# State's decay moved from TensorE to VectorE, the first routing begun with 21 of 24 tiles, the first gathered tiles turned singly

## The chip, the cores and the metric

The kernel runs on one core of one Trainium2 chip. The metric is the device time of one execution in microseconds, the median of several runs.

## The reference

Three stages follow each other. The sizes are B=4 batches, H=8 heads, S=768 steps, D=48; then N=3072 tokens of 384 values, E=8 experts with 1024 hidden values and room for N/E = 384 tokens each; then a layer of width 768.

```python
for t in range(S):                                   # recurrence
    cur = einsum('bhd,bhe->bhde', u[None] * k[:, :, t], v[:, :, t])
    y[:, :, t] = einsum('bhd,bhde->bhe', r[:, :, t], state + cur)
    state = w[None, :, :, None] * state + einsum('bhd,bhe->bhde', k[:, :, t], v[:, :, t])
# routing: all (token, expert) scores x @ w_gate in falling order; a token takes the
# first expert that still has room
out[mask_e] = maximum(x[mask_e] @ w1[e], 0) @ w2[e]  # for each expert e
h = maximum(maximum(x @ m1, x @ m2), x @ m3)         # last layer, all tokens
return h @ m_out
```

## The kernel before

**Recurrence.** Time is cut into 6 chunks of 128 steps; with 4 batches that makes NU = 24 units, and unit `u` belongs to batch `u % 4`. Within a unit the steps are handled at once: r and k are scaled by powers of the decay (`scale`, VectorE), TensorE forms `scores`, VectorE masks them (`mask`), and `values` sums the masked scores times v and r times the batch's state as it was after the previous chunk. The state is kept in `blocks`, a copy per batch. `grow` computes the next state in PSUM: eight products of `fade` (a diagonal matrix of the decay over 128 steps) with `blocks`, and on top of them eight products of scaled k with v. ScalarE copies the sum back to `blocks` (`block_state`). The units of the first chunk have no old state and skip the `fade` products; the last four units don't grow. The current step's own term is made by GpSimd (`products`: k scaled by `npow`, then r times k; `dot_v`) with TensorE's `dots` between, and added by VectorE in `finish`, which gives a row tile of x. TensorE turns it (`turn`), ScalarE copies the turned tile to `xts`, and TensorE multiplies it with the gate's weights (`gate`); ScalarE copies the logits.

The engines run orders written out by hand, one round per unit: TensorE scores, grow, dots, gate, values, turn; VectorE scale, finish, mask; GpSimd products, dot_v; ScalarE block copies, dots, logits, the store of x and the copy to `xts`. Units are loaded by SP's queue into eight buffers, each load once its buffer is free, and after the last of them the four matrices of the last layer (`given_m`). They are split into a high part (ScalarE, `hi_m`) and a low part (VectorE, `lo_m`, twelve slices), which VectorE and ScalarE do between other things from unit 18 on.

**First routing.** One expert's tokens are found by a search for the score threshold, digit by digit: `begin` makes each token's best score, choice and integer key; then six rounds of a comparison (`above`, VectorE), a count over all 24 tiles (TensorE), `reach` and `flag` (VectorE), the digit (TensorE). A subtraction `lo_m` stands behind each comparison. Then the tokens' places are summed and two one-hot products (`one_row`, `one_tile`) give the list of ids. For the first expert all of this is exposed; later routings run inside the expert before.

**Experts.** GpSimd gathers the tokens' rows (three tiles of 128) with indirect DMAs; TensorE transposes them (`turned`), ScalarE and VectorE split them, and TensorE does three products for each one in full precision. Between the stages TensorE runs products that only keep it busy (`keep_warm`).

## Time and profile before

| | us |
|---|---|
| median of three runs | 719.68 (717.58 to 720.1) |
| the profiled execution | 718.56, its span 716.8 |
| TensorE busy | 669.3, 93% of the span |
| VectorE busy | 450.9, 63% |
| ScalarE busy | 203.1, 28% |
| GpSimd busy | 169.8, 24% |
| mean granted TensorE clock | 0.966 of full |

The busy shares are means over stages with different limits: the recurrence, the first routing, and the eight experts with the last layer, in which TensorE works without a break. The span is that of the profiled execution; the device time holds some 1.8 us more.

### The profile page before, as it was taken

What the parts mean: (1) busy time and instruction counts of PE and PEld (TensorE: products, weight loads), DVE (VectorE), ACT (ScalarE), POOL (GpSimd) and SP (SyncE); (2) the same over time, 40 slices, a digit from 0 to 9 for tenths busy, and PEclk for the clock granted to TensorE, in tenths of its full rate; (3) what the DMA queues carried; (4) which work ended last, traced back from release to release, by engine and by line L of the source; (5) the groups of instructions that cost most, each with busy time, mean ns of one, the idle gap of its engine ahead of it and who ended that gap; (6) DMA issues with size and microseconds to landing.
All of it is one profiled execution on the core that took longest, in us unless ns stands there. A gap on an engine that the chain in (4) does not pass through costs nothing.

```text
span 716.8 us, 16281 instructions
## 1 busy us (share of the span) xinstructions
PE 669.3 (93%) x6415; PEld 641.5 (89%) x6415; DVE 450.9 (63%) x1098; ACT 203.1 (28%) x420; POOL 169.8 (24%) x185
## 2 busy tenths in 40 slices
PE   6889999745999999999999999999999999999995
PEld 5779989635899999999999999999999999999995
DVE  7736655786856876686768577756876683362230
ACT  5212224402312411331152115212411341152121
POOL 6957775403003101110111022002101131011001
PEclk9999998857999999999999999999999999999998
DMA  8987784105005001400410041005001314000000
GB/s 204 252 234 216 198 278 175 47 1 190 19 1 210 34 2 54 156 33 0 157 51 33 0 179 41 22 0 208 33 0 62 147 52 191 0 1 34 1 1 33
DMA packets 18049, 63.65 MB, mean 89 GB/s; under 512 B 3280, under 2 KB 7120, under 8 KB 15952
## 3 DMA queue, kind: packets, MB, share of 16 engines
q0 software_dynamic: 5376, 34.61, 13.1%
q1 hardware_dynamic: 9168, 23.61, 12.1%
q10 hardware_dynamic: 3456, 4.72, 1.9%
q8 instruction: 37, 0.61, 0.4%
q14 instruction: 12, 0.10, 0.0%
HBM read 53.49 MB, written 9.44 MB: 88 GB/s over the span
## 4 chain that ended last, share of the span: by engine, by line
PE 89%; DVE 6%; issue 2%; POOL 1%; DMA 1%; ACT 0%; POOLq 0%; SPq 0%; DVEq 0%
PE bank L1144 24%; PE bank L1146 23%; PE bank L1145 23%; PE bank L989 4%; PE bank L1013 3%; PE bank L1007 2%; PE bank L1049 1%; PE bank L1058 1%; PE bank L1108 1%; PE bank L1068 1%; PE bank L1032 1%; PE bank L1140 1%; PE bank L1036 1%; DVE above L733 1%; DVE above L728 1%
## 5 line engine op out<-in xcount | busy, mean ns | idle before, releaser
L414 POOL DMA_INDIRECT raw<-in_w,w_row x16 | 17.6, 1098 | 235.0 <-issue 129.8
L450 POOL DMA_INDIRECT out<-ot,idsc x24 | 26.8, 1115 | 190.5 <-ACT ot L585 188.0
L1144 PE MATMUL bank<-hh,w2h 128*128 128x384 f32 x192 | 66.6, 347 | 1.4 <-DVE w2l L961 1.4
L1144 PE MATMUL bank<-xh,w1h 128*128 128x384 f32 x192 | 67.8, 353 | 0.0
L1146 PE MATMUL bank<-xh,w1l 128*128 128x384 f32 x192 | 64.7, 337 | 0.0
L1146 PE MATMUL bank<-hh,w2l 128*128 128x384 f32 x192 | 64.5, 336 | 0.0
L1145 PE MATMUL bank<-xl,w1h 128*128 128x384 f32 x192 | 64.5, 336 | 0.0
L1145 PE MATMUL bank<-hl,w2h 128*128 128x384 f32 x192 | 64.4, 336 | 0.0
L894 DVE TENSOR_TENSOR hl<-tmp_c,hh 128x384 fp32r<-128x384 f32 x48 | 26.8, 558 | 56.9 <-ACT hh L570 56.9
L567 ACT ACTIVATE tmp_a<-bank 128x384 f32<-128x384 f32 x48 | 23.6, 492 | 130.2 <-PE bank L1146 130.2
L557 ACT ACTIVATE hh<-bank 128x384 fp32r<-128x384 f32 x64 | 31.5, 493 | 77.0 <-PE bank L1146 76.9
L1144 PE MATMUL bank<-xh,m0h 128*128 128x384 f32 x144 | 49.8, 346 | 0.0
L1144 PE MATMUL bank<-moh,hh 128*128 128x384 f32 x144 | 48.7, 338 | 0.0
L1144 PE MATMUL bank<-xh,m2h 128*128 128x384 f32 x144 | 48.7, 338 | 0.0
L1144 PE MATMUL bank<-xh,m1h 128*128 128x384 f32 x144 | 48.6, 338 | 0.0
L1146 PE MATMUL bank<-xh,m0l 128*128 128x384 f32 x144 | 48.3, 335 | 0.0
L1145 PE MATMUL bank<-xl,m0h 128*128 128x384 f32 x144 | 48.3, 335 | 0.0
L1146 PE MATMUL bank<-xh,m2l 128*128 128x384 f32 x144 | 48.2, 335 | 0.0
L1146 PE MATMUL bank<-xh,m1l 128*128 128x384 f32 x144 | 48.1, 334 | 0.0
L1145 PE MATMUL bank<-mol,hh 128*128 128x384 f32 x144 | 48.1, 334 | 0.0
L1146 PE MATMUL bank<-moh,hl 128*128 128x384 f32 x144 | 48.1, 334 | 0.0
L1145 PE MATMUL bank<-xl,m2h 128*128 128x384 f32 x144 | 48.1, 334 | 0.0
(182 smaller groups left out, 1714.4 us busy)
## 6 DMA issues: line engine op xcount, KB each, us to landing
rk<-in_rk SPq DMA_DIRECT2D x48, 192.0 KB, 3.7
kv<-in_kv SPq DMA_DIRECT2D x24, 384.0 KB, 5.1
x_rows<-ysb ACTq DMA_DIRECT2D x24, 192.0 KB, 3.5
given_m<-in_m SPq DMA_DIRECT2D x3, 1152.0 KB, 10.9
given_m<-in_m_out SPq DMA_DIRECT2D x1, 1152.0 KB, 16.1
out<-ot,idsc POOLq DMA_INDIRECT x24, 2.6
xg<-x_rows,idg POOLq DMA_INDIRECT x21, 3.1
raw<-in_w,w_row POOLq DMA_INDIRECT x16, 7.8
```

Source lines behind the costliest of these rows:

```text
L414: g.indirect_dma_start(out=raw[i][:], out_offset=None, in_=(w1_d, w2_d)[i], in_offset=bass.IndirectOffsetOnAxis(ap=w_row[:, 0:1], axis=0), ...
L450: g.indirect_dma_start(out=out_d, out_offset=bass.IndirectOffsetOnAxis(ap=idsc[:, j:j + 1], axis=0), in_=ot[:, j, :], in_offset=None, boun ...
L557: a.activation(hh[:, f, :], bank[:, f % BANKS, 0:CAP], ACT.Relu).then_inc(s_hi, 1)
L567: a.activation(tmp_a[f % 2][:], bank[:, i % BANKS, 0:CAP], ACT.Copy).then_inc(s_br0, 1)
L728: inner.inc(v.tensor_tensor(thresholds(m)[:, tiles], left[:, tiles], level[:, tiles], ALU.is_ge))
L894: v.tensor_tensor(hl[:, f, :], tmp_c[f % 2][:], hh[:, f, :].bitcast(F32), ALU.subtract).then_inc(s_lo, 1)
L989: mm = pe.matmul(bank[:, par, n * P:(n + 1) * P], rk[u % Q][rows, 1, n, :], rk[u % Q][rows, 0, n, :], start=True, stop=True)
L1007: pe.matmul(bank[ts, 2 + b % 2, pair], rk[q][:, 0, n, ts], blocks[:, b, n, :, :], start=True, stop=False, skip_group_check=True)
L1013: mm = pe.matmul(bank[ts, 2 + b % 2, h * D:(h + 1) * D], att[b % 2][:, par, n, ts], kv[q][:, 1, h, :], start=first_chunk, stop=first_chunk ...
L1144: pe.matmul(out, wh_, ah, start=first, stop=False)
L1145: pe.matmul(out, wh_, al, start=False, stop=False)
L1146: return pe.matmul(out, wl_, ah, start=False, stop=last)
```

## The change

VectorE keeps the state in SBUF (`state`, cleared by GpSimd at the start) and after each unit computes state = decay x state + the unit's sum from PSUM, four instructions, one per pair of heads (`update`). `grow` holds only the products of k with v; they now write 64 rows and read 64 weight columns. ScalarE copies from `state` to `blocks`; `fade` is gone. `xts` has two buffers.

The beginning of the first routing is cut in two (`begin_first`): tiles 0 to 20 when their logits are there, the last three behind them; TensorE counts the first 21 before the last gate. The subtractions `lo_m` are spread anew: two in the loop, one before and one behind the second part, five behind the digits, two behind the lists, one in expert 0. `hi_m` slices 8 to 11 come after ScalarE's loop. `one_tile` is made by one instruction for every routing; in the first routing `one_row` is made in two halves, and TensorE starts its products on the first. Each of the first three gathers signals on its own, and TensorE transposes each tile as it comes.

```diff
+EARLY = NU - 3
+        state = at("state", [ROWS, B, NP, D], F32, (place[0] + 63) // 64 * 64)
-        xts = sb("xts", [P, KX, P])
+        xts = [sb(f"xts{i}", [P, KX, P]) for i in range(2)]
             g.memset(ones16[:], 1.0).then_inc(s_set, 1)
+            g.memset(state[:], 0.0).then_inc(s_set, 1)
             g.memset(blocks[:], 0.0).then_inc(s_set, 1)
...
-                                         bounds_check=N - 1, oob_is_err=False).then_inc(s_gath, 16)
+                                         bounds_check=N - 1, oob_is_err=False).then_inc(s_tile[j], 16)
...
-                act.wait_ge(s_gate, u)
-                a.copy(xts[:].rearrange("p k t -> p (k t)"), bank[:, TURNED(u), 0:X]).then_inc(s_xt, 1)
+                if u >= 2:
+                    act.wait_ge(s_gate, u - 1)
+                a.copy(xts[u % 2][:].rearrange("p k t -> p (k t)"), bank[:, TURNED(u), 0:X]).then_inc(s_xt, 1)
...
-                    a.activation(fade[rows_, n, :], ident[rows_, 64 * par:64 * par + D], ACT.Relu,
-                                 scale=powers[rows_, 7, 0, n:n + 1]).then_inc(s_fade, 1)
...
+            def update(u):
+                b = u % B
+                dve.wait_ge(s_stps, u + 1)
+                if u >= B:
+                    dve.wait_ge(s_block, 2 * (u - B) + 2)
+                for n in range(NP):
+                    ins = v.scalar_tensor_tensor(out=state[:, b, n, :], in0=state[:, b, n, :],
+                                                 scalar=powers[:, 7, 0, n:n + 1],
+                                                 in1=bank[:, 4 + 2 * (b % 2), n * D:(n + 1) * D],
+                                                 op0=ALU.mult, op1=ALU.add)
+                ins.then_inc(s_state, 1)
...
+            def begin_first(inner, part_):
+                tiles = (slice(0, EARLY), slice(EARLY, NU))[part_]
+                many = tiles.stop - tiles.start
+                m = DIGITS[0][1]
+                dve.wait_ge(s_logit, tiles.stop)
...
             for n in range(NU + 2):
...
                 if n < NU:
                     mask(n)
+                if 1 <= n < NU - B + 1:
+                    update(n - 1)
...
-                if n >= NU - 2:
+                if NU - 2 <= n < NU:
                     lo_m(n - (NU - 2))
+                if n == NU:
...
+                    begin_first(phase0, 0)
...
-            phase0 = begin(0)
-            lo_m(6)
+            lo_m(2)
+            begin_first(phase0, 1)
+            lo_m(3)
...
-                    lo_m(7 + n)
+                    lo_m(4 + n)
+            lo_m(9)
+            lo_m(10)
...
                 if u >= 2:
-                    pe.wait_ge(s_block, u * 2 - 2)
+                    pe.wait_ge(s_state, u - 1)
...
-                        pe.matmul(bank[64 * par:64 * par + D, where, n * D:(n + 1) * D], fade[:, n, :],
-                                  blocks[:, b, n, par, :], start=n == 0, stop=False, skip_group_check=True)
...
-                    mm = pe.matmul(bank[64 * par:64 * par + D, where, n * D:(n + 1) * D], kv[q][:, 0, h, :], kv[q][:, 1, h, :],
-                                   start=first_chunk, stop=True, skip_group_check=True)
+                    mm = pe.matmul(bank[64 * par:64 * par + 64, where, n * D:(n + 1) * D], flat[:, h * D:h * D + 64],
+                                   kv[q][:, 1, h, :], start=True, stop=True, skip_group_check=True)
...
+                if n == NU + 1:
+                    turn(n - 2)
                 if n >= 3:
                     gate(n - 3)
+                if n == NU + 1:
+                    pe.wait_ge(s_dotc, NU)
+                    pe.wait_ge(s_dve, FIRST_MARK["start"] + FIRST_MARK[("above", 0, 0)])
+                    count_first(0, EARLY)
...
-            pe.wait_ge(s_gath, 16 * CT)
-            for k in range(KX):
-                turned(0, k)
+            for j in range(CT):
+                pe.wait_ge(s_tile[j], 16)
+                for k in range(KX):
+                    mm = pe.transpose(bank[:, (T0 + k) % BANKS, j * P:(j + 1) * P], xg[:, j, k * P:(k + 1) * P], ident[:])
+                    if j == CT - 1:
+                        mm.then_inc(s_tfill, 1)
```

## Rows read from the trace of the kernel before

**Rows 1.** Windows: busy us of each engine, granted clock, DMA share, GB/s.
```profile
20.00:33.00 13.00, 12.19 (x307) 10.89 (x301) 9.56 (x13) 3.84 (x14) 13.00 (x12) 1.00 1.02 257
48.00:96.00 48.00, 48.00 (x1270) 44.61 (x1268) 29.66 (x40) 13.33 (x50) 35.33 (x28) 1.00 0.75 207
101.40:116.00 14.60, 13.00 (x255) 11.88 (x254) 5.96 (x9) 4.24 (x12) 6.77 (x7) 0.77 0.91 345
```

**Rows 2.** Chain that ended last, one unit's round: start, us on the chain.
```profile
72.48 1.09 PE bank L989 x16
73.57 0.49 PE bank L1032 x16
74.07 0.36 PE bank L1036 x16
...
75.42 0.22 PE bank L1013 x8
...
77.31 1.09 PE bank L989 x16
```

**Rows 3.** The same chain in a round without fade products.
```profile
24.12 0.49 PE bank L1036 x16
```

**Rows 4.** Groups of VectorE instructions by form: busy us, mean ns.
```profile
L646 DVE TENSOR_TENSOR ysb<-bank,dotv 128x384 f32<-128x384 f32 x24 | 13.4, 557 | 30.6 <-PE bank L1013 26.2 <-POOL dotv L398 4.4
...
L773 DVE SCALAR_TENSOR_TENSOR taken<-low,bank,open 128x24 f32<-128x24 f32 x7 | 1.7, 249 | 7.3 <-PE bank L1115 7.3
```

**Rows 5.** The chain in the first routing.
```profile
162.77 0.15 DVE mine_p L820
```

**Rows 6.** Timeline, the first routing's start: start us, us, engine, line.
```profile
139.34 0.17 ACT L477 COPY logit<-bank 128x8 f32<-128x8 f32 x1 [0.62 <-PE bank L1068]
139.54 0.35 DVE L695 TENSOR_REDUCE best<-logit 128x24 f32<-128x192 f32 x1
...
140.79 1.02 DVE L728 TENSOR_TENSOR above<-key,base 128x384 bf16<-128x384 uint16 x2
...
141.73 0.95 DVE L661 TENSOR_TENSOR m2l<-given_m,m2h 128x768 fp32r<-128x768 f32 x1
142.60 0.15 DVE L757 TENSOR_TENSOR reach<-bank,needc 32x8 f32<-32x8 f32 x1
```

**Rows 7.** Timeline, the first lists.
```profile
165.01 0.95 DVE L835 TENSOR_TENSOR one_row<-cols,row_i 128x768 bf16<-128x768 bf16 x1
...
166.02 0.82 PE L1129 MATMUL bank<-one_tile,one_row 128*32 128x24 bf16 x24 [3.27 <-DVE one_row L835]
```

**Rows 8.** Timeline, the first gathers and their transposes.
```profile
169.96 1.01 POOL L427 DMA_INDIRECT xg<-x_rows,ids  x1 [0.30 <-issue]
...
171.27 1.45 POOL L427 DMA_INDIRECT xg<-x_rows,ids  x1 [0.30 <-issue]
...
174.81 1.20 PE L1140 MATMUL bank<-ident,xg 128*128 128x128 f32 x9 [3.10 <-DMA xg<-x_rows,ids]
...
175.85 1.47 PE L980 MATMUL bank<-ident 128*128 128x128 f32 x12
```

**Rows 9.** Timeline, the first microseconds.
```profile
4.39 1.37 POOL L364 MEMSET blocks<- 128x1536 f32 x1
...
5.16 0.64 DVE L623 COPY rkpow<-powers 128x4 f32<-128x4 f32 x1
```

**Rows 10.** Groups of GpSimd instructions, 20 to 33 us: busy us, mean ns.
```profile
L398 POOL TENSOR_TENSOR dotv<-kv,dot 128x384 f32<-128x384 f32 x4 | 6.3, 1564 | 0.0
L392 POOL TENSOR_TENSOR prod<-rk 128x512 f32<-128x512 f32 x4 | 6.0, 1512 | 0.0
L388 POOL TENSOR_TENSOR kv<-kv,npow 128x384 f32<-128x384 f32 x4 | 4.0, 998 | 0.0
```

**Rows 11.** Timeline of TensorE, 33 to 37.3 us; in brackets the idle time before.
```profile
36.92 0.47 PE L1068 MATMUL bank<-wg,xts 128*64 128x8 f32 x9 [3.32 <-issue]
```

**Rows 12.** DMA queues, 33 to 36.9 us: packets, MB, share of 16 engines.
```profile
q8 instruction: 1, 0.02, 2.1%
```

More of the change, by code:

```diff
@@ L286, in build @@
         s_gath = sem("rows_gathered")
+        s_tile = [sem(f"first_rows_gathered{i}") for i in range(CT)]
         s_tfill = sem("rows_turned")
@@ L488, in block_state @@
                     rows = slice(64 * par, 64 * par + D)
-                    act.wait_ge(s_stps, u + 1)
+                    act.wait_ge(s_state, u + 1)
                     act.wait_ge(s_yps, u + 1)
-                    a.copy(blocks[rows, b, :, par, :],
-                           bank[rows, 4 + 2 * (b % 2), 0:NP * D].rearrange("p (n d) -> p n d", d=D)).then_inc(s_block, 1)
+                    a.copy(blocks[rows, b, :, par, :], state[rows, b, :, :]).then_inc(s_block, 1)
             flat = lambda t: t[:].rearrange("p k f -> p (k f)")
@@ L534, in _ @@
                 for s_ in range(2 * (n - 18), 2 * (n - 18) + 2):
-                    if 0 <= s_ < 12:
+                    if 0 <= s_ < 8:
                         hi_m(*divmod(s_, 3))
+            for s_ in range(8, 12):
+                hi_m(*divmod(s_, 3))
             def hi_w1(e, k):
@@ L703, in begin @@
                 compare(inner, 0)
-                if not (isinstance(ph, int) and ph == 0):
-                    assert inner.n == BEGIN_OPS, inner.n
-                return inner
+                assert inner.n == BEGIN_OPS, inner.n
             def resume(ph, marks):
@@ L830, in after_before @@
                                            tile_i[:].unsqueeze(2).broadcast_to([P, NU, LT]), ALU.is_equal))
-                inner.inc(v.tensor_tensor(one_tile[:, :, 0:LT], in_tile[:],
-                                          mine_p[:].unsqueeze(2).broadcast_to([P, NU, LT]), ALU.mult))
-                inner.inc(v.tensor_tensor(one_tile[:, :, LT:2 * LT], in_tile[:],
-                                          mine_u[:].unsqueeze(2).broadcast_to([P, NU, LT]), ALU.mult))
-                inner.inc(v.tensor_tensor(one_row[:], cols16[:, 0:LR].unsqueeze(1).broadcast_to([P, NU, LR]),
-                                          row_i[:].unsqueeze(2).broadcast_to([P, NU, LR]), ALU.is_equal))
-                inner.mark("tiles")
+                inner.inc(v.tensor_tensor(one_tile[:].rearrange("p t (two l) -> p t two l", two=2),
+                                          in_tile[:].unsqueeze(2).broadcast_to([P, NU, 2, LT]),
+                                          mine_pu[:].unsqueeze(3).broadcast_to([P, NU, 2, LT]), ALU.mult))
+                if inner.marks is FIRST_MARK:
+                    cuts = (slice(0, NU // 2), slice(NU // 2, NU))
+                else:
+                    cuts = (slice(0, NU),)
+                for i, tiles in enumerate(cuts):
+                    many = tiles.stop - tiles.start
+                    inner.inc(v.tensor_tensor(one_row[:, tiles], cols16[:, 0:LR].unsqueeze(1).broadcast_to([P, many, LR]),
+                                              row_i[:, tiles].unsqueeze(2).broadcast_to([P, many, LR]), ALU.is_equal))
+                    inner.mark(("tiles", i))
             def after_tiles(inner, ph):
@@ L925, in expert @@
                 for f in range(KG):
+                    if first and f == 2:
+                        lo_m(11)
                     s_ = B0_SLOT + 3 * f
@@ L1067, in gate, with count_first @@
                         ts = slice(64 * half, 64 * half + 64)
-                        mm = pe.matmul(bank[ts, TURNED(u), X:X + E], xts[:, k, ts], wg[:, k, :], start=(k == 0),
+                        mm = pe.matmul(bank[ts, TURNED(u), X:X + E], xts[u % 2][:, k, ts], wg[:, k, :], start=(k == 0),
                                        stop=(k == KX - 1))
                 mm.then_inc(s_gate, 1)
+            def count_first(t0, t1):
+                for t in range(t0, t1):
+                    mm = pe.matmul(bank[0:DIGITS[0][1], R, C_COUNT:C_COUNT + E], thresholds(DIGITS[0][1])[:, t],
+                                   choice[:, t, :], start=(t == 0), stop=(t == NU - 1), skip_group_check=True)
+                return mm
             pe.wait_ge(s_ident, 1)
@@ L1125, in sums @@
                 else:
-                    pe.wait_ge(s_dve, value("tiles"))
                     tp = 1 if first else TP
                     for t in range(0, NU, tp):
+                        if t == 0 or first and t == NU // 2:
+                            pe.wait_ge(s_dve, value(("tiles", t // (NU // 2))))
                         mm = pe.matmul(bank[0:tp * LR, R, C_IDS:C_IDS + tp * 2 * LT], one_row[:, t:t + tp, :],
@@ L1132, in sums @@
                 mm.then_inc(s_cnt, 1)
-            for slot_ in sorted(PLAN):
+            pe.wait_ge(s_dve, FIRST_MARK["start"] + FIRST_MARK[("above", 1, 0)])
+            count_first(EARLY, NU).then_inc(s_cnt, 1)
+            for slot_ in sorted(PLAN)[1:]:
                 sums(0, *PLAN[slot_], marks=FIRST_MARK)
```

62 lines of the change are left out of this document (28 added, 34 removed).

## The prediction

> **What bounds the kernel now.** I read the windows first, because a share of the whole span mixes three stages: 24 recurrence units up to about 135 us, the first routing up to about 168 us, and eight experts to the end. The experts are solid TensorE work that the change leaves as it is, so only the first 177 us are at stake. From 48 to 96 us TensorE is busy for 48.00 of 48.00 us at full clock, while VectorE has 29.66, ScalarE 13.33, GpSimd 35.33 and DMA a share of 0.75 [rows 1]. A busy TensorE may still be waiting inside, so the chain comes next: one unit's round, from scores to scores, is 77.31 - 72.48 = 4.83 us, and every piece of it is TensorE work on TensorE [rows 2]. In this stage a matmul removed is time removed. In the first routing it is the other way round: TensorE waits and VectorE's dependent steps set the pace.
>
> **The loop.** Each of the units 4 to 19 loses the eight `fade` products. In the chain they hold 0.49 us, and the `kv` products behind them 0.36 [rows 2]. A round without `fade` shows that the first products after the scores pay a start of their own: there the `kv` products hold 0.49 [rows 3]. So removal alone gives 0.49 + 0.36 - 0.49 = 0.36 us. But the new `kv` products load 64 weight columns instead of 48. The nearest form, 64 weight columns and 48 moving ones, takes 0.22 us for 8, or 27.5 ns, against 0.36 / 16 = 22.5 ns [rows 2]; 16 of them cost 0.08 more. Net 0.28 us a round; bounds are 0.36, if width costs nothing, and 0.25, a guess at a somewhat worse overlap. Of the 16 rounds I count 14: the first two end in long stops (below) where TensorE waits for something else. 14 x 0.28 = 3.9 us.
>
> **What takes its place.** VectorE gets four fused multiply-adds of 128x48 a unit, one operand in PSUM. That form isn't in the trace. One with a PSUM scalar and 24 elements takes 249 ns, a PSUM add of 384 elements 557 ns [rows 4], which puts 48 elements at 0.27 us, 1.08 for four end to end. From below, a small independent operation with a pointer scalar advances the chain by 0.15 us [rows 5], 0.6 for four. They are independent, but the accumulator is read from PSUM; I take 0.8. VectorE's round is then 29.66 x 4.83 / 48 = 2.98 plus 0.8, or 3.8 us of the new 4.55: hidden, with 0.7 to spare. Behind `update` in VectorE's queue stand the next `scale` and `finish`; `finish` feeds a transpose that comes a whole round later. TensorE's `grow` now waits for the update two units back, and the state's copy for `values` has four units of time. ScalarE's copies stay two a unit, from SBUF; its eight `fade` activations go, and nothing waited for them. `xts` has two buffers, so a copy no longer waits for the gate before it; that wait isn't in the chain, so it gives nothing. Loads are triggered by freed buffers and so move up with TensorE: 207 GB/s becomes about 220, below the 257 that 20 to 33 us show at a share of 1.02 [rows 1].
>
> **The first routing.** Its start waits for the last logits, copied at 139.34 + 0.17 = 139.51. Their road (last `finish`, transpose, gate) is reordered, and the counts of 21 tiles are put ahead of the last gate, but transposing earlier saves what they cost: nothing, 0.2 either way. Part 0 of the beginning runs in the gap in which VectorE waits for the last `values`, with the shared weights' subtractions moved out of it. Before, from 139.54 on, `best`, the keys, a comparison of all tiles (1.02) and a subtraction (0.95) lie ahead of `reach` at 142.60 [rows 6]. After, three tiles take about 0.2 for each of three dependent steps, 0.2 for 96 comparisons and 0.25 for the rest, ending near 140.55; the subtraction left there takes 0.87 more, so `reach` comes near 141.4. Gain 1.25 us (0.9 to 1.6). The later digits keep one subtraction each. At the lists, `one_row` in halves lets TensorE do 12 of its 24 products under the second half: 0.82 / 2 = 0.41 saved, 0.08 paid for one more instruction [rows 7], and joining the two `one_tile` products gives some 0.1. Together 0.45.
>
> **The first tiles.** Nine transposes start when the last gather lands, at 174.81; twelve warming ones follow at 175.85 [rows 8]. With two tiles turned earlier, three transposes remain. The copies to `xh` need the first of them: 0.35 us earlier; TensorE itself is free 0.6 earlier. Expert 0's second half then hangs on VectorE, so I take 0.4 (0 to 0.6).
>
> **What it costs.** Two subtractions (1.7 us) now run right after the ids, while GpSimd issues the gathers. An issue beside VectorE's weight subtraction took 1.45 us against 1.01 alone [rows 8]; one or two such collisions cost 0.4 to 0.9, none 0. I take 0.4. By the Trainium skill (SBUF — State Buffer, Who interferes with whom) a tensor_tensor does not hold up descriptor generation, which it marks as inferred; by it this term would be 0 and the sum 0.4 lower. The slower issue speaks against it, but it was also the third in a row.
>
> At the start GpSimd clears `state`, half the size of `blocks`, whose clearing took 1.37 us [rows 9]: 0.69 more. VectorE's copy of four elements at 5.16 took 0.64 us and ended at 5.80, as that clearing ended at 5.76 [rows 9]. So VectorE stood still behind GpSimd, on the road to the first scores. With `state` ahead the copy meets the longer clearing 0.69 later. The same section of that page of the Trainium skill says that a copy in a two-port mode and a GpSimd instruction shut each other out for the whole instruction; by that the full 0.69 is due. The trace agrees with the blocking; no run yet shows whether the delay reaches the end. Up to 33 us GpSimd is busy all the time and hands a delay on, but the stop at 33 us can swallow it. Between 0 and 0.69 I take 0.35.
>
> **The sum.** 3.9 + 1.25 + 0.45 + 0.4 - 0.4 - 0.35 = 5.25 us. The profiled execution took 718.56 us (span 716.8), so 713.3. The runs shown are 717.58, 719.68 and 720.1; with the profiled one their middle is 719.1, 0.55 above it. I move the forecast by 0.5: 713.8 us.
>
> **Rivals.**
> *The loop does not follow TensorE.* GpSimd's three operations cost 1.56 + 1.51 + 1.00 = 4.07 us a unit where VectorE works densely beside it, busy 13.00 of 13.00 us [rows 1, 10]. If `update` delays them by its own 0.8 us, the round is 4.87 and the 3.9 us are gone: 717.7. Against it: from 48 to 96 us GpSimd has a quarter of its time free [rows 1].
>
> *The long stops fall elsewhere.* At 33.6 us TensorE stops in the middle of a gate for 3.32 us, with no semaphore there, and goes on at 36.92 [rows 11]. In that stop one packet of 0.02 MB of the instruction queue is under way among saturated loads [rows 12]: I read it as code arriving late. A like stop comes later, when the shared weights load, and TensorE's clock falls after it: the two rounds from 101.40 to 116.00 take 14.6 us instead of 9.66, at a mean granted clock of 0.77, part of them at the lower level of 1.2 GHz [rows 1]. Shorter code moves the places. If that late stop misses the weights' burst, 4.9 us more are saved: 708.9. If another round is caught as badly, 4.9 are lost: 718.7. The Trainium skill (Runtime: NRT & Kernel Launch, Instruction fetch mechanics) calls crossing from one code block to the next mostly hidden. The stop at 33.6 us differs from that, and the measurement decides.
>
> *Slower: VectorE becomes the bound.* Its round is 2.98 us plus four times c. From c = 0.46 it passes 4.83 and the loop is slower than now. To end over 3.6 us slower it must also eat the other 1.35: (3.6 + 1.35) / 16 = 0.31 a round, or c = 0.54 us. The dearest small PSUM operation in the rows is half that. At c = 0.6 the loop loses 0.55 x 16 = 8.8, net 7.4: 726.5.
>
> *The routing does not begin earlier.* If the last logits come later by what the 21 tiles' counts take, the 1.25 goes: 715.1, inside the forecast's range.
>
> **How the numbers follow.** 0.5% is 3.6 us, about what a measurement of this kernel can tell: 716.1 and below is faster, 723.3 and above slower. The forecast has 0.58, with a range of its own of 711 to 716.3. The loop not following has 0.12 (717.7), a stop less 0.12 (708.9), a stop more 0.12 (718.7), VectorE as bound 0.06. Faster: 0.58 + 0.12 = 0.70. Same: 0.12 + 0.12 = 0.24. Slower: 0.06. The range takes in the stops of either kind: 708.6 to 718.8.
>
> **What would show it.** Right: rounds of 4.5 to 4.6 us, solid TensorE, between 48 and 90 us; updates of 0.6 to 1.1 us a unit; `reach` 1 to 1.5 us nearer to the last logits; transposes of the first two tiles before the last lands; VectorE's copy near 5.2 us longer by 0.7. Wrong: TensorE waiting for `state` or for GpSimd within rounds, or stops of TensorE without a releaser that differ in number or length from now. The last is likeliest to spoil it: the stops are worth as much as the gain.

## The result, and the profile after

The changed kernel takes 710.86 us (median of 4 runs, 709.9 to 713.73) against 719.05 for the kernel before beside it (4 runs, 717.58 to 720.1): a ratio of 0.9905, 95% interval 0.9883 to 0.9927. The profiled execution takes 711.27 us, its span 709.5, which is 7.3 less than before. The forecast was 713.8. A run more than 1.5% above the fastest of its kernel counts as slow and is left out; that is one run each of two kernels below.

The windows of the kernel after, for the last two stretches of [rows 1]: busy us of each engine, granted clock, DMA share, GB/s.

```profile
48.00:96.00 48.00, 47.32 (x1160) 43.77 (x1158) 38.06 (x84) 15.32 (x52) 40.76 (x32) 1.00 0.79 218
...
101.00:116.00 15.00, 13.02 (x301) 11.67 (x299) 9.98 (x21) 7.58 (x17) 10.36 (x9) 1.00 0.84 317
```

From 48 to 96 us VectorE has 38.06 us of work where it had 29.66, and TensorE still sets the pace: the 0.68 us in which it isn't busy are one stop, from 50.42 to 51.09 us. The late stretch, where the clock's mean was 0.77, now keeps 1.00. One round on the chain that ended last, to lay beside [rows 2]:

```profile
70.50 1.09 PE bank L1020 x16
71.59 0.60 PE bank L1060 x16
72.19 0.43 PE bank L1073 x16
72.62 0.35 PE bank L1092 x12
...
75.07 0.97 PE bank L1020 x13
```

The round is 4.57 us, all of it TensorE work, where it was 4.83. The `kv` products (L1060) hold 0.60 us; without `fade` but 48 columns wide they held 0.49 [rows 3]. What pays for this is in the groups of VectorE and of GpSimd from 48 to 96 us:

```profile
L666 DVE SCALAR_TENSOR_TENSOR state<-state,powers,bank 128x48 f32<-128x48 f32 x42 | 8.2, 256 | 0.0
```
```profile
L390 POOL TENSOR_TENSOR kv<-kv,npow 128x384 f32<-128x384 f32 x10 | 19.8, 1978 | 0.0
L394 POOL TENSOR_TENSOR prod<-rk 128x512 f32<-128x512 f32 x11 | 14.0, 1274 | 0.0
L400 POOL TENSOR_TENSOR dotv<-kv,dot 128x384 f32<-128x384 f32 x11 | 9.1, 829 | 7.2 <-ACT dot L507 7.2
```

The first stop in the loop, on the chain, and the two late ones, in TensorE's timeline (in brackets the idle time before). "issue" and "<-issue" mean that no semaphore released the engine:

```profile
31.89 1.09 PE bank L1020 x16
...
34.59 0.09 PE bank L1044 x3
34.68 2.78 issue
```
```profile
104.55 0.27 PE L1020 MATMUL bank<-rk 64*128 64x128 f32 x1 [0.91 <-issue]
...
111.00 0.32 PE L1060 MATMUL bank<-kv 128*64 128x48 f32 x3 [1.07 <-issue]
```

The stops are still there, at other instructions than in [rows 11]. The start of the first routing, for [rows 6]:

```profile
132.90 0.17 ACT L478 COPY logit<-bank 128x8 f32<-128x8 f32 x1 [0.91 <-PE bank L1092]
...
133.10 0.18 DVE L679 TENSOR_REDUCE best<-logit 128x3 f32<-128x24 f32 x1 [2.41 <-ACT logit L478]
...
133.81 0.26 DVE L685 TENSOR_TENSOR above<-key,base 128x96 bf16<-128x96 uint16 x1
...
134.12 0.95 DVE L657 TENSOR_TENSOR m1l<-given_m,m1h 128x768 fp32r<-128x768 f32 x1
134.99 0.15 DVE L778 TENSOR_TENSOR reach<-bank,needc 32x8 f32<-32x8 f32 x1
```

`reach` comes 2.09 us behind the last logits instead of 3.26. The first gathers, for [rows 8], and the first microseconds, for [rows 9]:

```profile
159.85 1.84 DVE L657 TENSOR_TENSOR mol<-given_m,moh 128x768 fp32r<-128x768 f32 x2
...
160.70 1.01 POOL L429 DMA_INDIRECT xg<-x_rows,ids  x1 [4.84 <-DVE ids L877]
...
162.02 1.01 POOL L429 DMA_INDIRECT xg<-x_rows,ids  x1 [0.30 <-issue]
...
163.03 3.50 DVE L986 TENSOR_TENSOR w1l<-raw,w1h 128x1024 fp32r<-128x1024 f32 x3 [1.34 <-ACT w1h L536]
...
163.33 1.81 POOL L429 DMA_INDIRECT xg<-x_rows,ids  x1 [0.30 <-issue]
...
165.11 0.55 PE L1279 MATMUL bank<-ident,xg 128*128 128x128 f32 x3 [0.69 <-DMA xg<-x_rows,ids]
...
167.26 0.55 PE L1279 MATMUL bank<-ident,xg 128*128 128x128 f32 x3 [1.60 <-DMA xg<-x_rows,ids]
...
167.63 1.26 ACT L548 ACTIVATE xh<-bank 128x384 fp32r<-128x384 f32 x3 [2.73 <-PE bank L1279]
```
```profile
4.38 0.73 POOL L365 MEMSET state<- 128x768 f32 x1
...
5.07 1.37 POOL L366 MEMSET blocks<- 128x1536 f32 x1
...
5.15 1.31 DVE L619 COPY rkpow<-powers 128x4 f32<-128x4 f32 x1
```

Where the 7.3 us of the two profiled spans come from, read as differences of the same marks on the two chains. "Solid" is a round without a stop; rounds are counted from 0, so unit 5's is round 5.

| stretch | before | after | gain |
|---|---|---|---|
| to the scores of round 5 | 31.11 | 31.89 | -0.78 |
| rounds 5 to 20, solid part (16 rounds) | 4.83 each | 4.58 each | 4.05 |
| rounds 5 to 7, above solid | 7.55 | 6.54 | 1.0 |
| rounds 18 to 20, above solid | 4.94 | 2.51 | 2.43 |
| scores of round 21 to the last logits | 18.43 | 18.68 | -0.25 |
| last logits to `reach` | 3.26 | 2.09 | 1.17 |
| `reach` to the end of the ids | 25.16 | 24.83 | 0.33 |
| ids to the last tile's transposes | 7.05 | 7.44 | -0.39 |
| those to expert 0's first matmul | 2.27 | 1.61 | 0.66 |
| that matmul to the end | 539.7 | 540.6 | -0.9 |

So 3.43 of the 7.3 us are stops with the slow clock behind them, which the sum of the prediction had at nothing.

The table compares one profile with one. Three kernels below run the same code in TensorE's loop (late clearing, late shared weights, old turning): their rounds 5 to 7 stand 5.4 to 6.7 us above solid, and the kernel before gave 6.69 in a second profile with nothing changed up to there (its shared weights spread later on). So the 1.0 us in rounds 5 to 7 is no more than what profiles of the same code differ by. In rounds 18 to 20 two of the three, loaded like the changed kernel, stand 1.28 and 2.06 us above solid.

### The profile page after: what moved, and what is told of

Read it like the earlier page. It is cut to its first block, busy times and chain, and to the rows that moved or that the text cites. A ratio compares the mean times of both kernels' runs of the same rounds, so it can differ in the third digit from the quotient of the medians.

```text
span 709.5 us, 15855 instructions
## 1 busy us (share of the span) xinstructions
PE 667.0 (94%) x6159; PEld 638.6 (90%) x6159; DVE 466.7 (66%) x1177; ACT 203.8 (29%) x412; POOL 173.8 (24%) x186
## 4 chain that ended last, share of the span: by engine, by line
PE 89%; DVE 6%; issue 2%; POOL 1%; DMA 1%; ACT 0%; POOLq 0%; SPq 0%; ACTq 0%; DVEq 0%
PE bank L1183 25%; PE bank L1185 23%; PE bank L1184 23%; PE bank L1020 4%; PE bank L1044 3%; PE bank L1038 2%; PE bank L1060 2%; PE bank L1082 2%; PE bank L1073 1%; PE bank L1092 1%; PE bank L1144 1%; PE bank L1179 1%; DVE above L754 1%; DMA xg<-x_rows,ids 1%; DVE above L749 0%
## 5 line engine op out<-in xcount | busy, mean ns | idle before, releaser
L1184 PE MATMUL bank<-xl,m1h 128*128 128x384 f32 x144 | 48.2, 335 | 0.0
```

The costliest lines, as they stand in the source:

```text
L1184: pe.matmul(out, wh_, al, start=False, stop=False)
```

## The experiments

The theory after this result: the solid rounds and the earlier routing are the change's own gain, some 5 us; the rest is where TensorE's code blocks end and what loads are under way when they do. Rivals: the stops are a fixed cost of a block's end; or the gain belongs to the routing alone.

**Code moved, work kept.** In front of the loop stand 16 or 32 matmuls of two columns, which nothing reads. The first two kernels are the changed one, the third is the kernel before.

```
+            for _ in range(16):     # 32 in the second and the third
+                pe.matmul(bank[0:32, 7, 0:2], ident[:, 0:32], ident[:, 0:2], start=True, stop=True)
```

> The changed kernel with 16 tiny matmuls (64 instructions) more on TensorE at the start, where TensorE waits anyway. Theory: TensorE's stops without a releaser stand at fixed places of its code, every 256 instructions, and come when that code lands late behind data transfers. Then each stop moves 64 instructions (32 pairs of weight load and matmul) up in the program: the one that stood 67 pairs after the start of round 5's scores comes after 35, in the dots; the ones at 15 pairs into round 19 and 29 into round 20 move into the end of round 18 and to about 110 pairs into round 19. Their length may change; time within 4 us of 710.9. Rival: the stops belong to data that arrive late, and stay at the same instructions; time the same within 0.5 us.

> The same with 32 tiny matmuls (128 instructions). Theory: the first stop comes 3 pairs after the start of round 5's scores, the others 64 pairs earlier in the program than in the changed kernel; time within 4 us of 710.9, not necessarily the same as with 64. Rival: same places, same time.

> The kernel before with the same 128 instructions more. Theory: its stop of 3.3 us after 67 pairs from round 5's scores moves to 3 pairs after their start, and the stop behind round 18's grow moves 64 pairs up into round 17; what the late stop costs (4.9 us with the slow clock behind it) changes, so that the time may differ from 719 by up to 5 us with no work changed. Rival: nothing moves, 719 within 0.5 us.

Measured: 0.9936 (0.9912 to 0.9961), 0.9941 (0.9922 to 0.996), and for the padded kernel before 1.0074 (1.0045 to 1.0104), all against the kernel before on the same chip. TensorE's timeline of the first, then of the second:

```profile
41.56 0.70 PE L1092 MATMUL bank<-wg,xts 128*64 128x8 f32 x9 [2.79 <-issue]
```
```profile
34.30 0.94 PE L1020 MATMUL bank<-rk 64*128 64x128 f32 x12 [0.48 <-issue]
...
43.46 0.81 PE L1060 MATMUL bank<-kv 128*64 128x48 f32 x14 [3.40 <-issue]
```

A round's matmuls run scores 16, `kv` 16, `uw` 16, gate 12, values 48, transposes 3, which makes 111. In the changed kernel and in the three kernels with the same loop code, the stops stand after 67 matmuls of round 5, 81 of round 6, 96 of round 7, 15 of round 19 and 29 of round 20: not each time at all of these places, nor with the same length (0.68 and 2.14 us at the third), but at no others. With the short padding they stand after 51 of round 6, 95 of round 18 and 109 of round 19, which is 30 or 31 places earlier; with the long one after 4 of round 5, 18 of round 6 and 63 of round 18, 63 places earlier each time. A tiny matmul is two weight loads and two matmuls in the trace (TensorE has 6159 matmuls in the changed kernel, 6191 with the short padding, 6223 with the long one), so the padding puts 32 and 64 matmuls in front. Stops follow the place in the code and not the work. Which place gets the long stop is another matter: in all three kernels it was expected in round 5 and came at the next place, in round 6; in round 5 the short padding left 0.2 us above solid, the long one a stop of 0.48.

What a stop waits for is in the packed traces as well. The instruction queue carries packets of 16384 bytes. In the fourteen profiles TensorE has 40 stops of 0.4 us and more without a releaser between 30 and 126 us, and each ends 1.2 to 1.8 us after the end of such a packet. Four of them:

| kernel | stop, us | the packet, us |
|---|---|---|
| before | 33.60 to 36.92 | 34.03 to 35.36 |
| changed | 34.68 to 37.46 | 34.83 to 36.07 |
| changed | 103.64 to 104.55 | 102.14 to 103.12 |
| short padding | 38.77 to 41.56 | 38.72 to 40.08 |

In the changed kernel's solid rounds such packets start 4.4 to 5.9 us apart, around the shared weights' loads 9.04 us (93.10 and 102.14). So a stop is code that arrives late. In the second trace the two stops lie 125 matmuls apart. By the Trainium skill (Runtime: NRT & Kernel Launch, Instruction fetch mechanics) code comes in blocks of 16 KiB, 256 instructions, which would be 128 pairs of weight load and matmul; the packets' size agrees with that and the spacing nearly. That crossing a block is mostly hidden, as the Trainium skill says there, does not hold here at 2.79 and 3.40 us.

The price of the place is large: the kernel before, with the same work and the tiny matmuls, lost 0.74%, 3.8 us between the medians, while its first scores come only 0.55 us later (10.10 against 9.55). In its profile rounds 8 to 17 take 50.11 us instead of 48.33 and rounds 18 to 20 20.36 instead of 19.43.

**The clearing of `state` put behind everything else that GpSimd sets up.**

```
-            g.memset(state[:], 0.0).then_inc(s_set, 1)
             g.memset(blocks[:], 0.0).then_inc(s_set, 1)
 ...
             g.memset(ones[:], 1.0).then_inc(s_set, 1)
+            g.memset(state[:], 0.0).then_inc(s_set, 1)
```

> The changed kernel with GpSimd's clearing of state put last among its constants. Theory: VectorE's copy near 5.15 us ends with the clearing of blocks at 5.8 instead of 6.5, the first scores come 0.7 us earlier (9.55 instead of 10.22), and as GpSimd sets the pace up to 33 us, round 5 also starts 0.7 us earlier; whether the end gains 0.7 or 0 depends on the first stop: if the code's arrival is timed by TensorE's own progress, 0.7; if by the loads that were queued long before, near 0. Rival to both: the copy is long for another reason, and nothing changes.

Measured: 712.48 us (708.59 to 714.17, 9 runs), ratio 0.9905 (0.9878 to 0.9933), the changed kernel's own. VectorE's copy of four elements takes 0.63 us again and the first scores come at 9.54. But the third `scale` then waits for its loads, and TensorE's clock falls (timeline, then windows of this kernel):

```profile
15.79 1.39 DVE L613 TENSOR_TENSOR rk<-rk,rkpow 128x1024 f32<-128x1024 f32 x1 [1.77 <-DMA kv<-in_kv]
```
```profile
12.00:20.00 8.00, 6.04 (x84) 5.60 (x84) 6.01 (x10) 0.32 (x2) 8.00 (x6) 0.64 0.97 217
20.00:33.00 13.00, 13.00 (x230) 11.88 (x230) 9.91 (x20) 3.40 (x11) 9.79 (x8) 0.70 1.01 250
```

The 0.7 us at the start are real, and getting them back does not reach the end: the loads set the pace there, at a DMA share of 0.97 to 1.01, and round 5 begins at 34.83 us instead of 31.89.

**The decay back on TensorE.** With it the `kv` products are 48 columns wide again and the clearing of `state` is gone; everything else of the change is kept.

```
-                if 1 <= n < NU - B + 1:
-                    update(n - 1)
...
+                        pe.matmul(bank[64 * par:64 * par + D, where, n * D:(n + 1) * D], fade[:, n, :],
+                                  blocks[:, b, n, par, :], start=n == 0, stop=False, skip_group_check=True)
```

> The changed kernel with the decay given back to TensorE (eight fade products a round, kv products 48 wide, no updates on VectorE, no clearing of state at the start); the earlier routing, the first tiles one by one and the second xts buffer stay. Theory (the loop follows TensorE, the earlier routing is worth about 1.2 us, the rest of the gain is where the stops fall): rounds 8 to 17 return from 4.58 to 4.83 us, first scores from 10.22 to about 9.55; loop without stops +3.5, start -0.7; the two late stops stand elsewhere, since TensorE's code a round is longer again, and may cost 0 to 2.4 us more than in the changed kernel. Median 714 to 717 (ratio 0.993 to 0.998). Rival one: the decay's place is worth nothing by itself and the routing and tiles carry the gain: 710 to 712 (ratio 0.989 to 0.992). Rival two: the routing's edits are worth nothing: 718 to 720 (ratio 1.000).

Measured: 717.39 us (10 runs), ratio 0.9975 (0.995 to 1.0001): inside the ratio that the theory said, and a little past its 717 us. The time alone doesn't exclude the second rival (1.000); the trace does. Rounds 8 to 17 take 4.83 to 4.84 us, but for one of 4.93. In the two profiles the scores of the last unit come 4.96 us later than in the changed kernel: 0.7 earlier at the start and 1.1 earlier in rounds 0 to 4, 1.4 later in rounds 5 to 7, 2.6 in rounds 8 to 17, 2.8 in rounds 18 to 20, where this stop stands:

```profile
104.55 0.63 PE L1085 MATMUL bank<-uw,prod 128*64 128x2 f32 x16 [2.41 <-issue]
```

From the last logits to `reach` it takes 2.08 us and from there to the ids 24.83, as in the changed kernel. So the routing's edits give their 1.5 us by themselves, and the decay's move gives the greater part: 4.0 us in solid rounds and, in these two profiles, 2.7 in stops, less 1.8 at the start.

**Narrow `kv` products.** What they no longer write is cleared once at the start, by two more matmuls, so the code's places move here too.

```
-                    mm = pe.matmul(bank[64 * par:64 * par + 64, where, n * D:(n + 1) * D], flat[:, h * D:h * D + 64],
+                    mm = pe.matmul(bank[64 * par:64 * par + D, where, n * D:(n + 1) * D], kv[q][:, 0, h, :],
```

> The changed kernel with its kv products 48 weight columns wide instead of 64, the unused rows of the two banks cleared once at the start. Theory (the wider products cost TensorE 0.11 us a round): the kv products hold 0.49 instead of 0.60 us on the chain, rounds 8 to 17 take 4.47 instead of 4.58, 19 rounds give 1.8 us less than the changed kernel: a ratio near 0.988. Rival (VectorE with GpSimd behind it now sets the round, so TensorE's time can't be taken out any more): rounds stay at 4.55 to 4.6 with TensorE waiting inside them, ratio 0.9905. Second rival: width costs nothing and the 0.11 is the products' own start: no difference in the chain.

The chain of this kernel:

```profile
55.25 1.09 PE bank L1020 x16
56.34 0.49 PE bank L1060 x16
...
59.72 1.09 PE bank L1020 x16
```

The round is 4.47 us and the products hold 0.49: width costs 0.11 us for the 16 matmuls of eight products, and VectorE and GpSimd allow more. The whole takes 710.5 us (4 runs), ratio 0.9878 (0.9835 to 0.992), not to be told from the changed kernel's: in the profile, round 19 takes 8.11 us with a stop of 1.78 and a clock of 0.55 to 0.60 behind it.

**Fewer loads ahead, units 4 to 11.**

```
+                if 4 <= u < 12:
+                    sp.wait_ge(s_yps, u - 3)
                 load(u)
```

> The changed kernel, with the loads of units 4 to 11 issued only once unit u - 4 has its sums, so that fewer loads are under way while TensorE crosses its first code blocks in the loop. Theory (a stop is a code block that arrives late behind saturated loads): the stops in rounds 5 and 6, together some 5 us above 4.6 us a round, shrink to under 2 us; rounds 5 to 7 fall from 20.3 to 16 or less; ratio 0.985 to 0.988. Rival one (the stop is a fixed cost of TensorE where a block ends): the stops keep place and length, within 0.5 us; ratio 0.990. Rival two (GpSimd's queue or the loads themselves set the pace to 33 us, and what the stop gives back they take): stops shrink but waits for loads or for the masks come in their place, and round 8 starts where it did, at about 52 us.

Windows, then TensorE's timeline:

```profile
33.00:51.00 18.00, 17.72 (x441) 16.60 (x441) 15.99 (x36) 5.62 (x20) 11.91 (x13) 1.00 0.76 215
...
61.00:74.00 13.00, 7.48 (x178) 6.80 (x178) 8.48 (x17) 2.81 (x10) 5.02 (x5) 0.99 1.04 279
```
```profile
64.61 0.37 PE L1062 MATMUL bank<-kv 128*64 128x48 f32 x5 [2.21 <-issue]
...
73.12 0.34 PE L1075 MATMUL bank<-uw,prod 128*64 128x2 f32 x6 [3.31 <-issue]
```

Rounds 5 to 10 are solid at 4.58 us (the first 4.65), at a DMA share of 0.76. Then the units from 12 on are loaded without the new wait, units 11 to 17 go out between 51.3 and 64 us, the share goes to 1.04, and the stops stand there: rounds 11 and 12 take 7.05 and 9.65 us. The stops have moved with the burst, which the rival of a fixed cost can't give. The time is 714.68 us (8 runs), ratio 0.9949 (0.9915 to 0.9983): the stops that I expected to shrink were put off and grew. Part of the loss comes before: VectorE's `scale` waits 1.08 us for a held-back load, TensorE 0.74 us for the mask behind it, and round 5 begins at 33.28 us instead of 31.89.

**The shared weights after the loop.**

```
+            sp.wait_ge(s_yps, NU - 1)
             for n in range(4):
                 load_shared(n)
```

ScalarE's and VectorE's splitting of them is moved behind the loop as well.

> The changed kernel with the shared weights' loads issued only after the last unit's sums, and what splits them moved behind the loop (a diagnosis, not an improvement: the first expert then waits for them). Theory (the late stops are code that arrives late behind the shared weights' burst): no stop above 0.3 us in rounds 18 to 20, which take 4.58 to 4.65 each, 13.9 instead of 16.25 together, with the granted clock at 1.00. Rival (a stop belongs to a block's end whatever the DMA does): stops of 0.9 to 1.1 us remain at the same instructions. In both the end may come later by the weights' road into expert 0, several us, so the whole time decides nothing here.

Windows:

```profile
96.00:101.00 5.00, 5.00 (x124) 4.60 (x121) 4.09 (x9) 1.51 (x5) 4.43 (x4) 1.00 0.25 89
101.00:116.00 15.00, 15.00 (x346) 13.68 (x347) 11.35 (x23) 5.01 (x16) 13.74 (x11) 1.00 0.12 43
```

TensorE is solid, and rounds 18 to 20 take 4.58 us each, 13.74 together instead of 16.25, and the instruction packets start at most 6.3 us apart there. This settles the late stops: without the weights' burst there are none. (The splitting beside it is gone as well, but no late stop had ScalarE or VectorE as its releaser.) `reach` then comes 5.43 us behind the last logits instead of 2.09, since the subtractions, and the late weights that they wait for, stand in VectorE's queue before it, and the whole stays where it was: 711.83, ratio 0.9896 (0.9856 to 0.9936).

**Loads spread over the loop**, the shared weights too.

```
+                if 4 <= u < 16:
+                    sp.wait_ge(s_yps, (1, 2, 2, 3, 4, 4, 5, 6, 6, 7, 8, 8)[u - 4])
                 load(u)
 ...
             for n in range(4):
+                if n:
+                    sp.wait_ge(s_yps, 17 + n)
                 load_shared(n)
```

> The changed kernel, complete, with its loads spread: units 4 to 15 are loaded four to seven units ahead instead of as soon as a buffer is there, the distance growing by one every two or three units, and the last three of the four shared weights wait for the sums of units 18, 19 and 20 instead of coming at once. Theory (all stops of TensorE are code blocks that arrive late behind a burst of loads, and they are all that stands between the changed kernel and solid rounds): no stop above 0.5 us between 32 and 118 us, all rounds from 5 to 20 at 4.58 to 4.65, the scores of the last unit at 113 to 114.5 us instead of 122.38, the rest as in the changed kernel: 700 to 704 us, ratio 0.975 to 0.980. Rival one (a block's end costs TensorE its stop whatever is under way): stops of together over 4 us stay, ratio 0.988 to 0.991. Rival two (the stops had hidden GpSimd's lag in its masks or the copies of the shared weights, which are late now): no stops, but waits for GpSimd in rounds 5 to 8 or for the weights in rounds 18 to 20; ratio 0.983 to 0.988.

Measured: 714.92 us (710.98 to 720.0, 6 runs), ratio 0.9917 (0.9885 to 0.9949): the expected 700 to 704 is far missed. The profiled execution is the slowest of the six. Its windows and its longest stop:

```profile
28.00:33.00 5.00, 5.00 (x81) 4.58 (x81) 4.08 (x8) 0.33 (x2) 2.94 (x3) 0.50 1.02 279
```
```profile
73.44 0.38 PE L1064 MATMUL bank<-kv 128*64 128x48 f32 x5 [2.45 <-issue]
```

TensorE was busy for 2.04 us of the four from 12 to 16 us, its clock then stood at 1.2 GHz from 16 to 40 us, and rounds 2 to 5 took 6.04 to 7.07 us. One stop remains where two units' loads come together (at 59.9 and 61.3 us; the DMA share stays about 1.0 to 74). Rounds 18 and 19 are near solid (4.58 and 4.81); in round 20 TensorE waits 0.74 us for ScalarE, which has itself waited 2.12 us for a weight that now comes later. The time is nearest to the first rival's and the waits in round 20 are the second's. The middle runs have no trace, so what they lost is not seen.

**The first tiles turned as before**, all three together.

```
             for j in range(CT):
                 pe.wait_ge(s_tile[j], 16)
-                for k in range(KX):
+            for k in range(KX):
+                for j in range(CT):
```

> The changed kernel with one edit taken back: TensorE waits for all three first tiles and turns them in the old order, tile by tile within each group of features. Theory (turning the first two early takes the copies to xh forward by 0.2 us, and expert 0 loses what its first matmul gained, because its second half hangs on VectorE): the copy to xh begins 0.55 to 0.6 us behind the last tile's landing instead of 0.37, expert 0's first matmul 0.4 us later, the end 0 to 0.3 us later: ratio 0.9905 to 0.991, not to be told from the changed kernel's by time alone. Rival (the turning is worth the full 0.4 us that the prediction took): expert 1 begins 0.4 us later too.

```profile
167.00 1.17 PE L1280 MATMUL bank<-ident,xg 128*128 128x128 f32 x9 [3.71 <-DMA xg<-x_rows,ids]
...
167.56 1.26 ACT L548 ACTIVATE xh<-bank 128x384 fp32r<-128x384 f32 x3 [3.01 <-PE bank L1280]
```

The copy to `xh` begins 0.56 us behind the last tile instead of 0.37, and expert 0's first matmul comes 2.24 behind it instead of 1.61. From that matmul to the end it is 540.16 us instead of 540.63. So in these two profiles 0.63 us are won and 0.47 of them lost again in the experts. Ratio 0.9883 (0.9841 to 0.9925): no difference in time.

**Narrow products, shared weights spread, two subtractions moved from the gathers into expert 0**; and the kernel before with the shared weights spread.

```
-                for s_ in range(2 * (n - 18), 2 * (n - 18) + 2):
+                for s_ in range(2 * (n - 19), 2 * (n - 19) + 2):
 ...
             for n in range(4):
+                if n:
+                    sp.wait_ge(s_yps, 17 + n)
                 load_shared(n)
 ...
-            lo_m(9)
-            lo_m(10)
```

> The changed kernel with three edits: kv products 48 columns wide; the last three of the four shared weights loaded when units 18, 19 and 20 have their sums, with ScalarE's copies of them one round later; the subtractions lo_m 9 and 10 moved from beside the first gathers into expert 0. Theory: rounds 6 to 20 take 4.47 to 4.5 us each, 18 to 20 too (13.5 instead of 16.25 together), no stop above 0.3 us after 90 us, the clock at 1.00 to 125 us; the third first gather's issue falls from 1.81 to 1.45 us or less and the last of the first tiles lands 0.3 to 0.4 us earlier behind the ids, which expert 0 takes or loses with its two more subtractions. With stops in rounds 5 to 7 like the changed kernel's: 705 to 708 us, ratio 0.981 to 0.985. Rival one (a block's end has its stop whatever the loads do): stops of 0.9 to 1.8 us stay in rounds 18 to 20, 709 to 711, ratio 0.987 to 0.990. Rival two (the subtractions have nothing to do with the slow third issue): the gathers keep 1.01, 1.01 and 1.81.

> The kernel before, with one edit: the last three shared weights loaded when units 18, 19 and 20 have their sums, and ScalarE's copies of them one round later. Theory (what the change gave in rounds 18 to 20 beyond 0.25 us a round was a lighter stop, which the loads decide and not the change): rounds 18 to 20 take 4.83 to 4.95 us each, 14.5 to 14.9 instead of 19.43 together; 714 to 716 us, ratio 0.993 to 0.996: more than half of what the whole change gave. Rival (the stops belong to the code's length alone): they stay, ratio 1.000.

The first takes 710.08 us (6 runs), ratio 0.9892 (0.9858 to 0.9925); the second 719.15 (12 runs), ratio 1.0008 (0.9981 to 1.0034). Both miss the theory's number, and both land on a rival's (709 to 711 us; a ratio of 1.000). TensorE's timeline of the one and of the other:

```profile
103.03 0.50 PE L1020 MATMUL bank<-rk 64*128 64x128 f32 x5 [1.23 <-issue]
```
```profile
104.37 0.63 PE L1051 MATMUL bank<-uw,prod 128*64 128x2 f32 x16 [1.60 <-issue]
```

The last unit's load and the first shared weight still go out together (94 us in the first), and that is enough: a stop of 1.23 us, with round 19 at 7.53 us and the clock at 0.50 for a while behind it; the DMA share is 0.97 from 97 to 100 us and 0.65 in the stop itself. So the first rival, a stop whatever the loads do, is not tested by this kernel; the late weights above exclude it. In the kernel before rounds 18 to 20 take 16.61 us instead of 19.43, but its median shows nothing of it, so a gain from this edit is not shown. The gathers of the first, without those subtractions; then the third one of the padded kernel before (each time VectorE's line first):

```profile
161.69 3.50 DVE L986 TENSOR_TENSOR w1l<-raw,w1h 128x1024 fp32r<-128x1024 f32 x3 [3.02 <-ACT w1h L538]
...
162.18 1.62 POOL L431 DMA_INDIRECT xg<-x_rows,ids  x1 [0.30 <-issue]
...
165.89 0.55 PE L1282 MATMUL bank<-ident,xg 128*128 128x128 f32 x3 [1.37 <-DMA xg<-x_rows,ids]
```
```profile
173.71 3.52 DVE L955 TENSOR_TENSOR w1l<-raw,w1h 128x1024 fp32r<-128x1024 f32 x3 [3.51 <-ACT w1h L540]
...
173.71 1.01 POOL L427 DMA_INDIRECT xg<-x_rows,ids  x1 [0.30 <-issue]
```

The third issue takes 1.62 us without the two subtractions; in the ten other profiles that have them there it takes 1.76 to 1.98, and in the three of the kernel before and its variants 1.01 to 1.52. But in the changed kernel the two are over at 161.69, before the second issue. What runs beside the third is another subtraction, that of expert 0's weights (`w1l`), in every kernel. In thirteen of the fourteen profiles the third issue begins 0.13 to 0.65 us after `w1l`, and in all thirteen it ends 2.10 or 2.11 us after the start of `w1l`. In the fourteenth, the padded kernel before, both begin at 173.71 and the issue takes 1.01. So an issue that begins inside this subtraction is held, one that begins with it is not.

`w1l` follows `w1h`, which waits for expert 0's weights, and their load is issued before the lists are made. In the changed kernel the ids are ready 5.18 us behind the start of that issue instead of 5.51, since the lists are shorter; the third issue's end stays bound to the weights and comes 5.32 us behind the ids instead of 4.96. That is nearly all of the -0.39: what the lists won, the gathers give back. From the ids to the last tile's transposes it is 7.22 us in the kernel without the two subtractions and 7.37 to 7.69 in those ten, but there `w1h` also begins earlier, 1.93 us behind the ids against 2.08 to 2.29. A cost of the two subtractions is not shown.

## Why the prediction was right, and where it was off

*The loop.* The step held: TensorE sets the round, `fade` gone is time gone. Sixteen rounds each gave 0.253 us, 4.05 in all, against 14 x 0.28 = 3.9. The term was 0.03 too high per round, because 64 weight columns cost 0.11 and not 0.08: with narrow products the round is 4.47, so removal alone gave the 0.36 that the prediction had. It was also two rounds too short, if the rounds with stops are counted with their solid part. That the two products agree within 4% is these two errors against each other.

*VectorE's price.* An update takes 256 ns per multiply-add and four of them 0.78 us against the 0.8 taken. VectorE's round is 38.06 x 4.58 / 48 = 3.63 us. The rival in which VectorE becomes the bound is excluded, and the one in which GpSimd is too: its `kv` product doubled from 0.99 to 1.98 us, yet it was busy 40.76 of 48 us and TensorE waited for nothing. At 4.47 us a round it still kept up.

*The stops.* Here the sum was wrong. The prediction had them at nothing in the forecast and priced them as two rivals, a late stop less (708.9) and one more (718.7). What came lies between the forecast and the first: 3.43 us less, and 2.43 of it late, where TensorE's clock did not fall this time. Their nature was as the prediction read it from [rows 11, 12]: padding moves them with the code, moving the loads moves them or takes them away, and each ends behind a packet of the instruction queue. Which place a change gives them could not have been read from the trace of before without counting the new code; the same change with 16 tiny matmuls in front stops for 4.5 us above solid in rounds 18 to 20 instead of 2.5.

*The number.* Without the stops the profiled execution gained 3.9 us, where the sum had 5.25; the start (-0.78 against -0.35), the end (-0.9 against nothing) and the road of the last logits make most of the difference. The stops then gave 3.4 us the other way. So it is luck that the time came within 3 us of the forecast: 710.86 lies just below the 711 to 716.3 that the forecast had for itself, and inside the whole range because that took in the stops.

*The first routing.* 1.17 us of 1.25, and 0.33 of 0.45 at the lists, in all runs with the new order within 0.02 us (except where the weights' subtractions came in between). At the lists one of the three profiles with the old order reaches 24.86 as well, because one instruction of VectorE (`sloti`) took 0.24 us in it; in the other two (25.16 and 25.15) and in the changed kernel it took 0.52 to 0.54. The road of the last logits, taken at nothing with 0.2 either way, cost 0.25.

*The first tiles and the gathers.* Priced at +0.4 and -0.4; together they came to 0.66 - 0.39 = +0.27 at expert 0's first matmul. The second has the right size by luck. The prediction let the two new subtractions collide with the issues; but the first issue begins when the first of them ends and takes 1.01 us, and the second has no instruction of VectorE beside it. What [rows 8] was read for, that an issue beside the subtraction of the weights is slower, is there, in the kernel before too; the change only moved the third issue further into it. The Trainium skill (SBUF — State Buffer, Who interferes with whom) says, marked as inferred, that such an instruction does not hold up descriptor generation. The thirteen held issues differ from that, and the measurement decides. The +0.66 is not fixed either: in four later profiles (narrow products, fewer loads ahead, late weights, spread loads) expert 0's first matmul comes 2.27 to 3.11 us behind the last tile, because TensorE's clock is at 0.50 to 0.7 there and the twelve warming products take 2.24 to 2.77 us instead of 1.47.

*The start.* The copy took 1.31 us, 0.67 more, as the blocking reading of [rows 9] gave, so its upper bound came in instead of the middle. That copy's length is shown to be GpSimd's clearing, since it falls back to 0.63 when the clearing is moved.

*Left open.* From expert 0's first matmul to the end the changed kernel takes 0.9 us longer; 0.47 of it may be what turning the tiles early won before (one profile each). For the rest no run has a cause, and the span from the ids to the end differs by as much between kernels with the same code there: 549.63 to 550.32 us with the new order, where the four with the low clock at expert 0's start are the longest, and 548.61 to 550.00 in the three profiles with the old one. No version here is faster than the changed kernel by more than the measurement can tell.

## What to carry to other kernels

Where a loop is solid work of one engine, price an edit by that engine's chain, round by round, in all rounds; that number was 0.28 us against a measured 0.25. Stops with no releaser are a separate account: count the code's place, look at the instruction queue's packets and the DMA share at that time, and give them a range of their own, since here they moved the whole by nearly as much as the edit did. To take them away, remove the burst: loads that are merely held back come later as a burst of their own.

## What was not expected of the hardware

- The same work with 32 tiny matmuls in front took 0.74% longer in the kernel before, 3.8 us between the medians, though they put off the first scores by 0.55 us only.
- After a stop of 1 to 3 us TensorE's granted clock was sometimes 1.00 and sometimes fell to 1.2 GHz for several us: behind the stops of 0.91 and 1.07 us of the changed kernel it stayed at 1.00, behind one of 1.23 it fell, and behind one of 1.60 in the kernel before with spread weights it stayed at 1.00, while behind one of the same length in the kernel before it fell.
- GpSimd's `kv` product of 128x384 went from 992 to 1978 ns and `dot_v`, of the same size, from 1564 to 829 when VectorE got its four updates a round; with the updates taken away again they took 993 and 1555. In the rounds looked at, the long one is each time the one that begins beside VectorE's `scale` (1.2 to 1.3 us).
- GpSimd's third indirect issue ends 2.1 us after the start of VectorE's subtraction when it begins inside it, in thirteen profiles of thirteen; beginning at the same time it takes 1.01 us.
